# Attention and two feed-forward layers on one core: score scale moved into the mask addition, row maximum written negated, low weights subtracted in four pieces, three weight blocks split early instead of seven

**Trace summary.** One profiled execution on the slowest core, in us unless ns is written; L12 is line 12 of the kernel. 1 busy time (PEld: TensorE's weight loads), 2 busy tenths in 40 slices (PEclk: granted clock), 3 DMA queues, 4 the chain that ended last, 5 costly groups with the idle time before them and its releaser, 6 DMA issues.

```text
span 1249.5 us, 20168 instructions
## 1 busy us (share of the span) xinstructions
PE 1206.7 (97%) x7296; PEld 1146.5 (92%) x7296; DVE 604.1 (48%) x1121; ACT 527.4 (42%) x1307; POOL 326.5 (26%) x270
## 2 busy tenths in 40 slices
PE   3689999999999999999999999999999999999999
PEld 3688999999999999999999999989999999999997
DVE  7788677576675765657742322232232323232322
ACT  6645545454554554545543523223232323232322
POOL 5455054343442434425428700000000000000000
PEclk9798999999999999999999999999999999999999
DMA  5343132121221211212114300001010101010000
GB/s 198 108 142 108 59 116 77 57 82 40 84 76 61 79 58 65 77 39 101 57 51 135 127 26 26 26 1 50 0 50 0 50 0 50 0 50 0 25 0 25
DMA packets 26315, 74.28 MB, mean 59 GB/s; under 512 B 2704, under 2 KB 10896, under 8 KB 26256
## 3 DMA queue, kind: packets, MB, share of 16 engines
q1 hardware_dynamic: 26256, 73.42, 17.6%
HBM read 60.83 MB, written 12.58 MB: 59 GB/s over the span
## 4 chain that ended last, share of the span: by engine, by line
PE 89%; DVE 5%; ACT 2%; issue 2%; DMA 2%; POOL 0%; SPq 0%; ACTq 0%; DVEq 0%
PE p_h L633 14%; PE p_h L635 13%; PE p_h L634 13%; PE p_y L669 7%; PE p_y L670 7%; PE p_y L668 7%; PE p_y L649 7%; PE p_y L651 7%; PE p_y L650 7%; PE p_score L597 1%; DMA qkv_raw<-qkv 1%; PE p_score L598 1%; PE p_turn L606 1%; DVE qk_hi L456 1%; PE p_turn L617 1%
## 5 line engine op out<-in xcount | busy, mean ns | idle before, releaser
L633 PE MATMUL p_h<-x_hi,w_hi 128*128 128x384 f32 x1024 | 350.7, 343 | 2.8 <-DVE g_raw L498 1.5
L635 PE MATMUL p_h<-x_hi,w_lo 128*128 128x384 f32 x1024 | 346.2, 338 | 0.0
L634 PE MATMUL p_h<-x_lo,w_hi 128*128 128x384 f32 x1024 | 345.7, 338 | 0.0
L505 DVE TENSOR_TENSOR g_raw<-p_h,g_raw 128x384 f32<-128x384 f32 x128 | 71.4, 558 | 385.3 <-ACT g_raw L425 385.3
L353 ACT ACTIVATE g_hi<-g_raw 128x384 fp32r<-128x384 f32 x256 | 134.4, 525 | 278.8 <-DVE g_raw L498 191.4
L633 PEld LDWEIGHTS p_h<-x_hi,w_hi 128*128 128x128 f32 x1024 | 194.6, 190 | 8.9 <-issue 4.0
L634 PEld LDWEIGHTS p_h<-x_lo,w_hi 128*128 128x128 f32 x1024 | 194.5, 190 | 4.8
L635 PEld LDWEIGHTS p_h<-x_hi,w_lo 128*128 128x128 f32 x1024 | 194.1, 190 | 0.0
L425 ACT ACTIVATE g_raw<-p_h 128x384 f32<-128x384 f32 x128 | 63.0, 492 | 277.2 <-PE p_h L635 276.7
L649 PE MATMUL p_y<-g_hi,w_hi 128*128 128x384 f32 x512 | 176.1, 344 | 0.0
L258 POOL TENSOR_TENSOR g_lo<-g_raw,g_hi 128x384 fp32r<-128x384 f32 x112 | 115.6, 1032 | 230.9 <-ACT g_hi L353 230.2
(11 more groups left out here) (80 smaller groups left out, 1653.4 us busy)
## 6 DMA issues: line engine op xcount, KB each, us to landing
qkv_raw<-qkv SPq DMA_DIRECT2D x60, 576.0 KB, 3.7
w_raw<-weights SPq DMA_DIRECT2D x32, 512.0 KB, 3.4
x<-y_out SPq DMA_DIRECT2D x32, 192.0 KB, 1.9
x_raw<-x SPq DMA_DIRECT2D x8, 768.0 KB, 4.8
y_out<-qkv SPq DMA_DIRECT2D x4, 576.0 KB, 3.9
out<-score_rows SPq DMA_DIRECT2D x8, 256.0 KB, 2.0
out<-prob_rows SPq DMA_DIRECT2D x8, 256.0 KB, 2.1
out<-qkv_raw SPq DMA_DIRECT2D x8, 256.0 KB, 2.1
```

What stands on the lines that cost most here:

```text
L633: pe.matmul(o, w_hi[:, f, cols], x_hi[:, c, :], start=(c == 0), stop=False)
L634: pe.matmul(o, w_hi[:, f, cols], x_lo[:, c, :], start=False, stop=False)
L635: last = pe.matmul(o, w_lo[:, f, cols], x_hi[:, c, :], start=False, stop=(c == KC - 1))
```

**Timings so far.**

- time before, median of 3: 1252.09 us (1250.59 to 1253.29)
- span of the profiled execution: 1249.5 us
- TensorE matmul busy: 1206.7 us (97%), 7296 matmuls
- VectorE busy: 604.1 us (48%)
- ScalarE busy: 527.4 us (42%)
- GpSimd busy: 326.5 us (26%)
- mean granted TensorE clock: 0.987
- PE in 0 to 31 / 31 to 62 / 62 to 93 / 93 to 125 us: 11.35 / 20.99 / 26.50 / 29.58 us busy
- PE in 200 to 400 us: 199.21 us busy

**Task.**

```python
# per head, for each chunk of 32 queries: keys = 8 memory keys + 16 left + 32 own + 8 right
scores = scale * np.matmul(q_c, k_full.transpose(0, 1, 3, 2))     # scale = 1/8
scores = scores - np.max(scores, axis=-1, keepdims=True)
a = np.exp(scores)
a = a / (np.sum(a, axis=-1, keepdims=True) + 1e-09)
out[:, :, c_start:c_end] = np.matmul(a, v_full)
# x: the heads side by side, 3072 tokens x 512
h = x @ w_in                                                      # 512 x 2048
g = np.maximum(h, 0.0) + alpha * np.minimum(h, 0.0)
x = g @ w_out                                                     # 2048 x 512
h = x @ w_in2
g = h * (1.0 / (1.0 + np.exp(-1.702 * h)))
return g @ w_out2
```

**Modification.** The scale of 1/8 is applied where the mask is added (one operation with a multiply and an add, from PSUM), so the stored scores are already scaled. The row maximum is written negated straight into row_shift; the operation that multiplied it by -1/8, its semaphore and the tile row_max are gone, and the exponential has no scale of its own. The low part of each weight block is subtracted in four pieces of 256 columns instead of one of 1024. EARLY goes from 7 to 3: three blocks (0 to 2) are split in the opening, and the first tile takes 13 instead of 9, block f + 3 in step "up f".

```diff
-EARLY, EARLY_AT = 7, 0
+EARLY, EARLY_AT = 3, 0
+W_PIECE = 256
...
-            for i in range(HEADS - EARLY_AT - 1, EARLY + 1):
-                load_weights(i)
+            load_weights(EARLY)
             load_group(HEADS)
             tile(0, weights=True)
...
             def split_weights(i):
                 pool.wait_ge(w_hi_done, i + 1)
-                pool.tensor_tensor(w_lo[:, i % FB, :], w_raw[:, i % 2, :], w_hi[:, i % FB, :],
-                                   ALU.subtract).then_inc(w_lo_done, 1)
+                for cols in (slice(n, n + W_PIECE) for n in range(0, 2 * MODEL, W_PIECE)):
+                    last = pool.tensor_tensor(w_lo[:, i % FB, cols], w_raw[:, i % 2, cols], w_hi[:, i % FB, cols],
+                                              ALU.subtract)
+                last.then_inc(w_lo_done, 1)
...
                     last = act.activation(probs[s][:, w, :], scores[s][:, w, :], ACT.Exp,
-                                          bias=row_shift[:, s, w:w + 1], scale=SCALE,
+                                          bias=row_shift[:, s, w:w + 1],
                                           accum_out=row_sum[:, s, w:w + 1])
...
-                dve.tensor_tensor(scores[s][:, :, :], score_bank[s][0:WQ, :].rearrange(windows, w=NW),
-                                  mask[:, bass.ds(part, NW), :], ALU.add).then_inc(masked, 1)
+                dve.scalar_tensor_tensor(out=scores[s][:, :, :], in0=score_bank[s][0:WQ, :].rearrange(windows, w=NW),
+                                         scalar=SCALE, in1=mask[:, bass.ds(part, NW), :], op0=ALU.mult,
+                                         op1=ALU.add).then_inc(masked, 1)
                 dve.wait_ge(masked, g + 1)
-                dve.tensor_reduce(row_max[:, s, :], scores[s][:, :, :], AX.X, ALU.max).then_inc(maxed, 1)
-                dve.wait_ge(maxed, g + 1)
-                dve.tensor_scalar(row_shift[:, s, :], row_max[:, s, :], -SCALE, None, ALU.mult).then_inc(shifted, 1)
+                dve.tensor_reduce(row_shift[:, s, :], scores[s][:, :, :], AX.X, ALU.max,
+                                  negate=True).then_inc(shifted, 1)
```

More of the change, by code:

```diff
@@ L105, in build @@
         alpha_sb = sb("alpha_sb", [P, FB])
-        row_max, row_sum, row_shift, row_total, row_inv = (
-            sb(name, [WQ, 2, NW]) for name in ("row_max", "row_sum", "row_shift", "row_total", "row_inv"))
+        row_sum, row_shift, row_total, row_inv = (
+            sb(name, [WQ, 2, NW]) for name in ("row_sum", "row_shift", "row_total", "row_inv"))
         table_probe = sb("table_probe", [P, 1])
@@ L139, in build @@
         qkv_hi_done, kv_lo_done, q_lo_done = sem("qkv_hi_done"), sem("kv_lo_done"), sem("q_lo_done")
-        score_ready, masked, maxed, shifted = sem("score_ready"), sem("masked"), sem("maxed"), sem("shifted")
+        score_ready, masked, shifted = sem("score_ready"), sem("masked"), sem("shifted")
         exp_done, sum_guarded, inverted, probs_ready = (
```

**After the run.** The kernel now needs 0.85% less time.

| | before | after |
|---|---|---|
| median time | 1251.6 us (1250.59 to 1253.29) | 1241.08 us (1239.10 to 1241.52) |
| ratio | | 0.9915, 95% interval 0.9901 to 0.9929 |
| span of the profiled execution | 1249.5 us | 1237.3 us |
| that execution's own time | not recorded | 1239.10 us, the fastest of its kernel |
| mean granted TensorE clock | 0.987 | 0.993 |

A forecast was written before the change was run, and what follows sets the result against it. TensorE waits for the first eight heads' attention chain up to about 57 us, so only the opening and first tile can set the time: 10 - 4 - 1 + 2 = 7 us less, 1245 us, range 1239 to 1250.5.

The forecast's parts named there:

- The opening: Up to about 57 us, where TensorE waits for the first eight heads' attention chain: 10 us less.
- the six intervals: Opening, between the mask additions of heads 1 and 7: about 29 us instead of 38.9.
- The mechanism named: Opening: VectorE stands behind GpSimd's weight-block split; pieces cut each such wait to one piece, estimated 0.75 us.
- the removal of the shift: Opening: the row shift leaves the attention chain, where exponentials wait for it; it took 2.34 us, 0.17 by itself.
- the shift's stall: Opening: 2.17 us of stall taken off the 6.5 us a head, leaving 4.3 us.
- Four blocks out of the opening: Four of seven splits leave the opening, 1.04 us each on ScalarE; heads with a block 5.2 us, others 4.5.
- The first tile: Takes the four blocks: 4 us for steps, plus 1 for lateness, less 2 for shorter VectorE waits.
- four more steps with a block: First tile: four more steps in which blocks cost TensorE time, 1 us each.
- their late arrival: First tile: blocks now come only three ahead, plus 1 us.
- shorter waits: First tile: VectorE's waits are shorter there too, 2 us taken off.
- The later tiles: After the first tile: TensorE, nearly always busy, hides the rest.
- The way to the other side: First tile: late blocks idle TensorE 3 us at each of four, clock falls, gain eaten: 1255 us; slower given 0.06.

**Why the prediction was right, and which of its reasons was not.**

The kernel got faster by 10.5 us (1251.6 to 1241.08 us, ratio 0.9915); the forecast was 7 us less, 1245 us. The main cause is the four pieces: put into the kernel before and nothing else, they gave 1239.78 us, ratio 0.9898 (0.9878 to 0.9918). The other two parts add nothing to that which the runs can show: with all three parts the ratio was 0.9915 (0.9901 to 0.9929).

**The opening: 10 us less forecast, 9.7 measured.** The forecast was that the six intervals between the mask additions of heads 1 and 7 shrink from 38.9 us to about 29; they measure 29.0. Of these 9.9 us the four pieces alone took 7.7. The mechanism named, VectorE behind GpSimd, is the one that the runs bear out. A row shift, a subtraction or a product of VectorE that reads only SBUF and starts while GpSimd subtracts a weight block ends with that GpSimd instruction or one operation after it: 2.34 us for a row shift that takes 0.17, 2.61 for low queries that take 0.56. With pieces of about 0.74 us a row shift took 0.48 and low queries 0.99 us in the same head. The Trainium skill, "SBUF — State Buffer", section "Who interferes with whom", says that VectorE and GpSimd share a pair of ports as an exclusive lock that is held for a whole instruction; by that rule the wait is one instruction long, and these rows agree. The same section says that on trn2 a reduction never contends; the trace agrees: the row maximum of the kernel before took between 0.682 and 0.684 us all 64 times, also where it ran inside a weight block (35.34 to 36.02 us, GpSimd's block from 34.26 to 36.95).

**The reason that did not hold: the removal of the shift.** The prediction named it first among what the change does to the chain, and took the shift's stall, 2.17 us a head, off as a gain without asking which part of the change brings it. With the scale in the mask addition and the negated maximum alone, whole blocks and seven of them early, the kernel took 1253.28 us, ratio 1.0004 (0.9994 to 1.0014), and the mask addition after head 1's came 1.5 us later, not 2.2 earlier. The shift was merely the operation that happened to meet GpSimd's block. Without it the low queries met it (2.61 us), and after them the normalise operation met the next block (2.58 us). What had to be counted was the length of GpSimd's instruction and which VectorE operations follow, not the stall at the one operation that showed it. Beside four pieces the removal shortened the six intervals by 1.0 to 1.1 us, with no gain in the whole kernel that the runs show.

**Four blocks out of the opening: counted as a saving, worth little with pieces.** The forecast had 5.2 us for a head that carries a block and 4.5 for one that doesn't. In the changed kernel the first two intervals, with blocks, were 4.48 and 4.94 us, and the last four, without, averaged 4.9. Two at 5.2 and four at 4.5 make 28.4 us, three of each 29.1, and 29.0 were measured. That it came so near is in part luck: intervals with a block were over-estimated and those without under-estimated. With seven early blocks and pieces the six intervals took 30.2 us instead of 29.0, and that kernel took 1239.06 us in all. Fewer early blocks show a gain only where blocks are whole: three early blocks alone gave 1248.27 us, ratio 0.9974. There the move takes the waits out of the last heads, 5.7 us, and puts part of them into the first tile, 2.6 us.

**The first tile: 3 us more forecast, 1.4 us less measured.** The sum had 4 us for four more steps with a block, 1 for their late arrival and 2 back for shorter waits. TensorE's idle time between "up 2" and the tile's output rose from 5.7 to 7.1 us, 1.4 instead of 3. Which part of the sum was off depends on what else is in the kernel. The move of four blocks alone raised the idle time by 5.0 us (5.7 to 10.7) with whole blocks and the shift, as forecast, but by 1.8 with whole blocks and the negated maximum, and by 2.1 and 1.3 with pieces. Going to pieces alone lowered it by 1.3 to 4.4 us in the four pairs of kernels that differ in nothing else; the forecast was 2. The rest of the difference is clock. The granted clock of the stretch was 0.94 before and 0.98 after, and TensorE's busy time for the same matmuls fell from 81.35 to 78.54 us. In the kernel before the clock went to its lower level (0.50 in 78 to 81 and in 99 to 105 us) just behind the two stretches with the longest idle times, in which TensorE was busy 0.40 of 3 us (75 to 78) and 0.90 of 3 (96 to 99). In the changed kernel it stayed at 1.00 behind 1.01 of 3 us (87 to 90) and fell to 0.63 behind 1.33 of 3 (105 to 108). So waits in the first tile can cost clock as well as idle time, but these traces do not settle when, and it was not tried. The clock of the first tile was 0.94, 0.96 or 0.98 in the eight kernels, 0.98 also in the one with the negated maximum alone, which gained nothing. The mean clock of a whole execution of the kernel before ran from 0.986 to 0.999 without the time following it (1249.76 and 1253.39 us on one chip, both at 0.996), so it is not shown that these 2.8 us are in the 10.5 us of the medians.

**The later tiles** were to hide the rest, and did: 556.8 and 556.7 us from the first tile's output to the last.

**Missed: the start of the second layer.** There too VectorE's low part of g waited for a weight block, 2.00 us before and 1.06 after, and 0.9 us of the span came from it. The prediction looked at the opening and the first tile alone.

**The way to the other side**, late blocks that starve TensorE in the first tile, did not come about: the changed kernel has only 1.4 us more idle time there. With three early blocks alone, whole and with the shift, it was 5.0 us, and that kernel was still faster than the one before by 3.4 us.

**The size.** 7 us forecast, 10.5 by the medians and 12.2 between the two profiled spans: opening -9.7, first tile -1.4, start of the second layer -0.9, and 0.2 in the rest. The term that was mis-sized is the first tile, +3 against -1.4, of which +1.4 is idle time and -2.8 clock.

**What to carry to other kernels.**

Where VectorE operations on SBUF are stretched to the end of a GpSimd instruction, cut the GpSimd instruction: four pieces cost 0.43 us more per undisturbed block on an engine with slack and took 13 us off this kernel. Do not credit the removal of one stalled operation with its stall before asking which operation comes to stand at the same place. Moving blocks out of a tight stretch helps only as far as its waits are not met again where it goes, and can be worth nothing once the waits are short.

**What the runs showed of the hardware.**

- Cutting one 128 x 1024 subtraction on GpSimd into four cost little: 2.83 us against 2.40 when undisturbed, 0.72 to 0.74 us a piece. In the opening of the changed kernel, where VectorE works beside them, four pieces took 3.5 to 4.0 us, and one piece took up to 1.19 us, so GpSimd waits for VectorE as VectorE waits for GpSimd.
- A scaled mask addition (multiply and add, first input in PSUM, mask in bfloat16) takes as long as the plain addition, 0.68 us for 96 x 512. A negated maximum takes as long as a plain one, 0.68 us.
- Mask additions, of which one input is in PSUM, were not stretched: all 64 of the kernel before took 0.675 to 0.687 us, also the one at 34.63 us inside a weight block (34.26 to 36.95). In the changed kernel the one at 9.11 us, which ran as GpSimd subtracted low keys (8.90 to 10.16 us), took 0.69 us.
- A reciprocal was not stretched either: 0.173 to 0.177 us all 64 times in the kernel before.
